# A gate prologue in three pieces of 256 columns, in a chunked recurrent-memory kernel with two mixture stages

### What is the reference?

```python
for t in range(S):
    m_new = np.maximum(f_gate[:, :, t] + m, i_gate[:, :, t])
    f_stab = np.exp(f_gate[:, :, t] + m - m_new)
    i_stab = np.exp(i_gate[:, :, t] - m_new)
    m = m_new
    C = f_stab[:, :, None, None] * C + i_stab[:, :, None, None] * np.einsum('bhd,bhe->bhde', vt, kt)
    n = f_stab[:, :, None] * n + i_stab[:, :, None] * kt
    h_tilde = np.einsum('bhde,bhe->bhd', C, qt)
    denom = np.maximum(np.abs(np.einsum('bhd,bhd->bh', n, qt)[:, :, None]), 1.0)
    y[:, :, t] = sigmoid(o_gate[:, :, t]) * h_tilde / denom
# x = y as (3072, 320)
logits = x @ phi                       # softmax over tokens: dispatch; over slots: combine
slot_out[e] = relu((dispatch.T @ x)[e] @ w1[e]) @ w2[e]
x = combine @ slot_out
return ((x @ w_a) * (x @ w_b)) @ w_out
```

### Which lines change?

Each operation of the prologue is done in three pieces of 256 columns (4 chunks, one block of a unit), the running maximum carried from piece to piece, and each piece has its own write to scratch and its own read for unit 0. The constant rows, which ScalarE and VectorE copied from the constants with a cast, come from two new inputs by DMA. The scratch of G has the chunk as its first index. ScalarE's first operation is a copy of one element, ahead of the constants. The order on the SyncE queue around the loop's start, TensorE's order ahead of the loop, and the places of the tanh of the output gates are others. The 16 transposes on TensorE ahead of the first exponents stand in one group.

```diff
+def exponent_rows(c):
+    left = np.tile(c[0:R_ALL, C_L:C_L + 128], (1, NCP))
+    right = np.tile(c[0:R_MASK + R_B, C_R:C_R + HU * L], (1, NCP))
+    return bf16_pairs(left), bf16_pairs(right)
...
-        scr_G = nc.dram_tensor("scratch_G", [3, HEADS, S], BF16).ap()
+        scr_G = nc.dram_tensor("scratch_G", [NC, 3, HEADS, L], BF16).ap()
...
+            def load_rows(r):
+                landed = ld_exp[1] if r else ld_piece[0]
+                sp.dma_start(LEw[r][0:R_ALL], lrows).then_inc(landed, 16)
+                sp.dma_start(REw[r][0:R_MASK + R_B], rrows).then_inc(landed, 16)
...
+            def load_G(r, u, pairs, landed):
+                rows = RE[r][L + R_B:R_ALL, pairs]
+                src = scr_G[:, :, u * HU:(u + 1) * HU].rearrange("(c a) k h t -> (a k) c (h t)", a=2)
+                sp.dma_start(rows, src[:, pairs]).then_inc(landed, 16)
+
+            def store_piece(k):
+
+                sp.wait_ge(parts_b, k + 1)
+                sp.dma_start(scr_b[:, :, SP_ * k:SP_ * k + SP_], PT[:, :, SP_ * k:SP_ * k + SP_]).then_inc(b_out, 16)
+                sp.wait_ge(parts_G, k + 1)
+                sp.dma_start(scr_G[CB * k:CB * k + CB].rearrange("c k h t -> h (c k) t"),
+                             PG[:, CB * k:CB * k + CB].rearrange("h c k t -> h (c k) t")).then_inc(G_out, 16)
+
+            def load_piece(k):
+
+                if k == 0:
+                    sp.wait_ge(ld_piece[0], 32)
+                sp.wait_ge(b_out, 16 * (k + 1))
+                sp.dma_start(piece(LE[0][L:L + 3 * HU], k), scr_b[0:HU, :, SP_ * k:SP_ * k + SP_].rearrange("h k s -> (h k) s")).then_inc(ld_piece[k], 16)
+                sp.wait_ge(G_out, 16 * (k + 1))
+                load_G(0, 0, slice(2 * k, 2 * k + 2), ld_piece[k])
...
             sp.wait_ge(ld_const, 16)
-            for n in range(3):
-                load_keys(n)
-                load_lower(n)
+            load_keys(0)
+            load_lower(0)
+            load_rows(0)
+            load_keys(1)
+            load_lower(1)
+            store_piece(0)
+            load_piece(0)
+            load_keys(2)
+            load_lower(2)
+            store_piece(1)
+            load_piece(1)
+            load_rows(1)
+            store_piece(2)
+            load_piece(2)
+            load_exponents(1)
+            load_keys(3)
+            load_lower(3)
             for part in range(2):
                 load_og(0, part)
...
-                if n in (5, 6, 8, 10, 14, 16):
-                    load_og(*((1, n - 5) if n < 8 else (2, (n - 8) // 2) if n < 14 else (3, (n - 14) // 2)))
+                if n in (4, 6, 8, 10, 14, 16):
+                    load_og(*((1, (n - 4) // 2) if n < 8 else (2, (n - 8) // 2) if n < 14 else (3, (n - 14) // 2)))
...
+            act.wait_ge(turn_zero, 1)
+            s.copy(nmrow[:, 0:1], psT[0][0:1, 0:1]).then_inc(eG_done, 1)
             act.wait_ge(ld_const, 16)
             load_upper(0)
-            left_rows(s.copy, 0)
-            right_rows(s.copy, 0).then_inc(rows_done, 1)
...
-            for u in range(2):
-                half_tanh(u)
-                sigmoid(u)
+            for k in range(NBLK):
+                act.wait_ge(G_done, k + 1)
+                s.copy(part_G(0, k), chunks(GB, k)).then_inc(cut_done, 1)
+                act.wait_ge(b_done, k + 1)
+                s.copy(piece(PT[:, 0], k), piece(GB, k, S)).then_inc(b_cut, 1)
+                act.wait_ge(R_done, k + 1)
+                s.copy(part_G(1, k), chunks(GR, k)).then_inc(cut_done, 1)
+                s.activation(piece(eG, k), piece(GB, k), ACT.Exp).then_inc(eG_done, 1)
+                act.wait_ge(b_left, k + 1)
+                s.copy(piece(PT[:, 1], k), piece(GR, k, S)).then_inc(b_cut, 1)
+                load_upper(k + 1)
+                if k == 1:
+                    spread(0)
...
+                if n in (3, NB - 2):
+                    half_tanh(n // NBLK - 1 if n == 3 else NU - 1)
+                elif n >= 5 and n % NBLK == 2 and n < NB - 2:
                     half_tanh(n // NBLK)
-                if n >= 7 and n % NBLK == 2:
-                    sigmoid(n // NBLK)
+                if n in (4, NB - 1):
+                    sigmoid(0 if n == 4 else NU - 1)
+                elif n >= 6 and n % NBLK == 0:
+                    sigmoid(n // NBLK - 1)
...
+            def running_max(k):
+
+                start = m_g[:, SP_ * k - 1:SP_ * k] if k else -1e30
+                v.tensor_tensor_scan(piece(m_g, k), piece(f_g, k), piece(i_g, k), start, ALU.add, ALU.max).then_inc(m_done, 1)
...
+            running_max(0)
             v_.wait_ge(m_done, 1)
...
+            forget_sums(0)
+            gate_parts(0)
+            for k in range(1, NBLK):
+                running_max(k)
+                middle(k - 1)
+                v_.wait_ge(m_done, k + 1)
+                forget_sums(k)
+                lowest(k - 1)
+                gate_parts(k)
+            middle(NBLK - 1)
...
             weights(0)
+            decays()
             state(0)
+            exponents_of_tokens()
...
             def exponents(n):
                 u, blk = n // NBLK, n % NBLK
-                if blk == 0:
-                    pe.wait_ge(ld_exp[u % 2], 16 * 3 * (u // 2 + 1))
+                if u == 0:
+                    pe.wait_ge(ld_piece[blk], 16 * 2 if blk else 16 * 4)
+                elif blk == 0:
+                    pe.wait_ge(ld_exp[u % 2], 16 * 2 * (u // 2) + (16 * 4 if u % 2 else 0))
...
-            keep_clock(psY, WARM // 2)
+            token_exponents(0)
+            scores(0)
+            token_exponents(1)
+            keep_clock(psY, WARM)
+            exponents(0)
+            token_exponents(2).then_inc(eG_t, 1)
             pe.wait_ge(dm_done, 1)
...
-            scores(0)
-            keep_clock(psY, WARM // 2)
-            exponents(0)
-            exponents(1)
+            mm(psT[1][:, 0:192], cs[0:HEADS, C_IND:C_IND + 128], dm.rearrange("r u c -> r (u c)")).then_inc(dcy_ps, 1)
             updates(0)
             for n in range(NB):
                 if n == 0:
                     inner(n)
+                    exponents(1)
```

More of the change, by code:

```diff
@@ L58 @@
 NT = B * NCP
+SP_ = S // NBLK
 WARM = 16
@@ L107, in constants, with bf16_pairs, build @@
     return c
-def build(nc, qT, kk, og, ig, fg, phi, w1, w2, wab, wo, cst, out):
+def bf16_pairs(x):
+    bits = x.astype(np.float32).view(np.uint32)
+    bits = ((bits + 0x7FFF + (bits >> 16 & 1)) >> 16).astype(np.uint16)
+    return np.ascontiguousarray(bits).view(np.float32)
+def exponent_rows(c):
+    left = np.tile(c[0:R_ALL, C_L:C_L + 128], (1, NCP))
+    right = np.tile(c[0:R_MASK + R_B, C_R:C_R + HU * L], (1, NCP))
+    return bf16_pairs(left), bf16_pairs(right)
+def build(nc, lrows, rrows, qT, kk, og, ig, fg, phi, w1, w2, wab, wo, cst, out):
     with ExitStack() as ctx:
@@ L187, in build @@
         vb = [view(take(2 * VB), 2 * VB).rearrange("r (a n) -> r a n", a=2) for _ in range(NV)]
-        LE = [view(take(S // 2), S // 2).bitcast(BF16) for _ in range(2)]
-        RE = [view(take(HU * S // 4), HU * S // 4).bitcast(BF16).rearrange("r (h c t) -> r h c t", h=HU, c=NCP)
-              for _ in range(2)]
+        LEw = [view(take(S // 2), S // 2) for _ in range(2)]
+        REw = [view(take(HU * S // 4), HU * S // 4) for _ in range(2)]
+        LE = [x.bitcast(BF16) for x in LEw]
+        RE = [x.bitcast(BF16).rearrange("r (c n) -> r c n", c=NCP) for x in REw]
         Wb = [view(take(512), 512).rearrange("r (c h t) -> r c h t", c=2, h=HU) for _ in range(2)]
@@ L206, in build @@
         GB, GR = gview(6, 2 * S), gview(8, 2 * S)
-        PT = gview(10, 3 * S).bitcast(BF16).rearrange("r (k n) -> r k n", k=3)
+        PT = gview(10, 3 * S)[:, 0:3 * S // 2].bitcast(BF16).rearrange("r (k n) -> r k n", k=3)
+        PG = gview(10, 3 * S)[:, 3 * S // 2:3 * S].bitcast(BF16).rearrange("r (c k t) -> r c k t", c=NC, k=3)
         t2_g = gview(14, S)
@@ L277, in build @@
         ld_exp = [sem(f"ld_exp{i}") for i in range(2)]
-        b_out, G_out, rows_done_1 = sem("b_out"), sem("G_out"), sem("rows_done_1")
+        ld_piece = [sem(f"ld_piece{k}") for k in range(NBLK)]
+        b_out, G_out = sem("b_out"), sem("G_out")
         b_done, b_cut, b_left = sem("b_done"), sem("b_cut"), sem("b_left")
@@ L282, in build @@
         m_done, cut_done, R_done = sem("m_done"), sem("cut_done"), sem("R_done")
-        G_done, eG_done, eG_t, eGt_done, dm_done, dcy_ps, dcy_done, rows_done = (
-            sem(n) for n in ("G_done", "eG_done", "eG_t", "eGt_done", "dm_done", "dcy_ps", "dcy_done", "rows_done"))
+        G_done, eG_done, eG_t, eGt_done, dm_done, dcy_ps = (
+            sem(n) for n in ("G_done", "eG_done", "eG_t", "eGt_done", "dm_done", "dcy_ps"))
         tanh_done = sem("tanh_done")
@@ L351, in out_ps, with piece, chunks, part_G @@
             return ps[[4, 5, 7][t % 3]]
[L353 to L363, removed]
+        def piece(x, k, base=0):
+            return x[:, base + SP_ * k:base + SP_ * k + SP_]
+        def chunks(x, k):
```

(100 more changed lines are left out.)

### Where does the old version spend its time?

How to read it: one execution, slowest core, us unless ns; L and a number is a source line. 1 busy time by engine, 2 the same in 40 slices (tenths; PEclk the granted TensorE clock), 3 DMA queues, 4 the chain that set the end, 5 groups by cost and what they waited for, 6 DMA issues and landing times.

```text
span 262.2 us, 7937 instructions
## 1 busy us (share of the span) xinstructions
PE 237.8 (91%) x3256; PEld 196.8 (75%) x3256; DVE 174.5 (67%) x453; ACT 112.2 (43%) x203; POOL 77.1 (29%) x114
## 2 busy tenths in 40 slices
PE   0188999789999899988999989999999999999995
PEld 0175999688998899876588355666677779999995
DVE  7881789777796878797287133667998766554450
ACT  0966244375664866563160032535500024444431
POOL 8222128363654747486014013310000000000000
PEclk9999999999999999999999999999999999999999
DMA  3975389887899787807999999930000002222222
GB/s 98 326 226 148 132 273 335 270 281 246 304 332 327 244 290 243 327 4 227 397 431 421 423 423 441 401 151 0 2 0 0 0 2 86 89 78 100 78 101 75
DMA packets 17251, 54.63 MB, mean 208 GB/s; under 512 B 3296, under 2 KB 6784, under 8 KB 16064
## 3 DMA queue, kind: packets, MB, share of 16 engines
q1 hardware_dynamic: 16016, 52.16, 54.7%
q10 hardware_dynamic: 1200, 1.97, 2.6%
HBM read 49.89 MB, written 4.23 MB: 206 GB/s over the span
## 4 chain that ended last, share of the span: by engine, by line
PE 82%; DVE 5%; ACT 4%; issue 3%; DMA 3%; SPq 1%; POOL 0%; ACTq 0%; DVEq 0%; POOLq 0%
PE ps L1055 72%; PE ps L1280 4%; PE ps L1150 3%; DMA small<-cst 2%; DMA scratch_G<-xTreg 1%; PE ps L1156 1%; PE ps L1286 1%; ACT freg L684 1%; DMA attn<-scratch_G 1%; ACT attn L361 1%; DVE attn L361 1%; PE ps L1222 1%; DVE attn L842 1%; DVE attn L857 1%; DVE attn L830 1%
## 5 line engine op out<-in xcount | busy, mean ns | idle before, releaser
L1055 PE MATMUL ps<-attn 40*64 40x41 f32 (+3 forms) x2016 | 83.9, 253 | 5.9 <-issue 3.9
L1055 PEld LDWEIGHTS ps<-attn 128*64 128x64 f32 (+2 forms) x2016 | 76.2, 138 | 14.6 <-issue 8.4
L830 DVE SCALAR_TENSOR_TENSOR attn<-attn,small,ps 128x41 f32<-128x41 f32 x176 | 31.5, 251 | 8.2 <-PE ps L1055 8.2
L555 POOL TENSOR_TENSOR attn<-attn 128x160 f32<-128x160 f32 x48 | 21.3, 465 | 47.0 <-issue 32.2
L665 ACT ACTIVATE attn<-ps 128x512 f32<-128x512 f32 x24 | 14.4, 599 | 38.1 <-PE ps L1055 38.0
L1055 PE MATMUL ps<-Whr,Phr 128*128 128x320 f32 x96 | 30.0, 313 | 0.0
L1055 PE MATMUL ps<-Wlr,Phr 128*128 128x320 f32 x96 | 29.7, 309 | 0.0
L1055 PE MATMUL ps<-Whr,Plr 128*128 128x320 f32 x96 | 29.7, 309 | 0.0
L1055 PE MATMUL ps<-woreg,tlow 128*128 128x320 f32 x96 | 26.3, 433 | 0.0
L1055 PEld LDWEIGHTS ps<-woreg,tlow 128*128 128x128 f32 x96 | 18.1, 190 | 7.8 <-issue 0.5
L1024 DVE TENSOR_TENSOR Plr<-tail,Phr 128x512 fp32r<-128x512 f32 x20 | 13.8, 691 | 13.0 <-ACT Phr L733 13.0
(11 more groups left out here) (166 smaller groups left out, 359.4 us busy)
## 6 DMA issues: line engine op xcount, KB each, us to landing
attn<-kk SPq DMA_DIRECT2D x24, 576.0 KB, 5.6
front<-w SPq DMA_DIRECT2D x10, 512.0 KB, 5.8
tail<-w SPq DMA_DIRECT2D x10, 512.0 KB, 8.6
xTreg<-w SPq DMA_DIRECT2D x4, 1280.0 KB, 14.7
xreg<-og SPq DMA_DIRECT2D x8, 480.0 KB, 7.0
xreg<-w SPq DMA_DIRECT2D x3, 1280.0 KB, 12.8
front<-wab SPq DMA_DIRECT2D x1, 3840.0 KB, 16.5
out<-tlow SPq DMA_DIRECT2D x24, 160.0 KB, 1.8
```

The costliest lines, as they stand in the source:

```text
L555: last = g.tensor_tensor(ksb[n % 2][:, c, 0:HU * D].rearrange("r (h e) -> r h e", h=HU), knb[n % NK][:, c], last_col[:, c].unsqueeze(2).to ...
L830: last = v.scalar_tensor_tensor(out=C[:, cc + 1, p], in0=C[:, cc, p], scalar=dcy[:, 2 * u + p, cc:cc + 1], in1=pUv[:, p, c, 0:VW], op0=ALU ...
L1055: return t_.matmul(o_, l_, r_, start=start, stop=stop)
```

### How fast was the old version?

| | before |
|---|---|
| median of 3 runs | 263.12 us (262.34 to 264.71) |
| the profiled execution | 263.99 us, span 262.2 us |
| granted TensorE clock | 1.00 |
| busy in the span | PE 237.8 us (91%), DVE 174.5 (67%), ACT 112.2 (43%), POOL 77.1 (29%) |
| a load of keys (576 KB), issue to landing | 5.6 us, median of 24 |
| chain that ended last | PE 82%, DVE 5%, ACT 4%, issue 3%, DMA 3% |

### Faster or slower?

The kernel now needs 3.4% more time.

The changed kernel takes 271.74 us (median of 6 runs, 269.98 to 274.45) beside 262.55 us of the kernel before: ratio 1.0345, 95% interval 1.029 to 1.040, so it is slower by 3.4%. Two of the six runs (274.28 and 274.45 us) fell in a slower state of the chip, and every ratio here compares the fast runs alone. The profiled execution took 271.81 us with a span of 270.0 us, 7.8 us more than before.

A forecast was written before the change was run, and what follows sets the result against it. The prediction took the kernel to be bound by latency where the change acts, the chain ahead of TensorE's first exponents. It summed -6 + 2.5 to about 3.6 us less, 259.5 us, range 255.5 to 264.0.

The forecast's parts named there:

- First exponents near 16 us instead of 22.2: Loop start: less arithmetic, no casts or table-load wait ahead of the first write let TensorE's exponents start about 6 us earlier.
- the first piece's parts at about 9 us: Prologue: first piece's parts ready at about 9 us, their write and read, behind keys and rows, at about 15.
- The third read lands near 25 us: SyncE queue: three pieces in sequence, each a 2.46 us write, 1.76 us read and about 1 us issue.
- A stall of 2 to 3 us in the early loop: Early loop: second unit's rows and block 3's keys arrive at about 29 to 30 us, wanted at 27.
- the share of 0.93 in the loop: Loop: DMA engines busy 0.93 at 303 GB/s, first output gates (0.96 MB) added, so lost lead is hardly made up.
- The rival that was named: Early loop starved by keys and gates behind round trips: 6 us gained, 9 lost, 266 us; slower by over 1%: 0.14.
- The sum as written, -6 + 2.5: Whole kernel: 6 us gained at the loop's start, 2.5 given back in the stall, stated as about 3.6 us less.

### Why was the prediction wrong?

**The main cause.** The kernel became slower because the constant rows come in by transfers of 82 and 76 rows, which occupy only a few of the 16 DMA engines, and the scratch writes queued behind them land only when those few are done. With nothing but the two transfers padded to 96 and 80 rows, the changed kernel took 264.85 us instead of 271.74 (ratio to the kernel before 1.0028 instead of 1.0345). Put into the kernel before, ahead of its scratch write, the odd transfers cost 1.7% and stretched that write from 2.5 to 6.82 us; the even ones, with more bytes, cost 0.6% and made it 2.9 us.

The traces agree: between 31 and 32 us, with TensorE waiting for the third piece, the DMA engines of the changed kernel are busy 0.13 of the time, as much as two of sixteen; in the kernel before with the odd transfers put in, the share stands at 0.26, four of sixteen, and then at 0.13. The Trainium skill, "DMA: Bandwidth & Descriptors", "Why a DMA increments its semaphore by 16 and not by 1" ("How many engines (k)"), states that a transfer from these queues takes the largest number of engines up to 16 that divides the slowest dimension of both sides, and the lowest-numbered ones. By that rule 82 rows run on 2 engines, 76 on 4, and 96 and 80 on 16; the steps of 0.26 and 0.13, and the times with odd and with padded rows, agree. An estimate from that page's split and the 52 GB/s that the changed kernel's trace shows at a share of 0.13 (31.0 to 31.4 us): the first two engines carry half of 123 KB and a quarter of 228 KB, 118 KB each, or about 4.7 us at 26 GB/s, beside the 4.3 us by which the write grew (6.82 - 2.5).

**Where the lost time lies.** Taken by ScalarE's exp of each block, the changed kernel is 2.1 us ahead of the kernel before at block 0, 3.7 behind at block 2, 6.0 at block 3 and 7.5 at block 5, and 7.8 at the end. The 5.8 us between block 0 and block 2 stand mostly in the 5.25 us wait for the third piece, whose write took 6.95 us. The 2.3 us from block 2 to block 3 fall in a stretch at half the granted clock (0.53 from 34 to 40 us), behind that idle time; a block took 5.46 us there instead of 3.18. The last 1.5 us are mostly the wait of 1.29 us for the queries of block 4.

**The steps, one by one.**
- First exponents near 16 us instead of 22.2, 6 us gained: they came at 20.11. This is the step that failed. The prediction put the first piece's parts at about 9 us and gave their write and read, "behind keys and rows on the same queue", 6 us together, with nothing for the shape of those rows; the write was issued at 9.70 us and alone took 8.56. With padded rows it took 4.64 us and the exponents started at 16.91, so the rest of the term, arithmetic and transposes, was sized about right.
- "The third read lands near 25 us": TensorE got it at 34.17 us. With padded rows it was 25.54. The same mis-sized term, a second time: the constant rows for the second unit's buffer stand right ahead of the third write.
- A stall of 2 to 3 us in the early loop, and the rest of the lead kept: wrong also without the odd shape. With padded rows the first exponents were 5.3 us ahead (16.91 against 22.21), yet the time was no better than before (ratio 1.0028). A stall of the forecast size did come (2.41 us for the queries of block 4), but ahead of it ScalarE waited 3.57 us for the output gates, and behind it the granted clock was 0.50: the exps went from 5.2 us ahead at block 3 to 1.45 behind at block 5. With block 4's inputs put first as well and the first tanh one block later, they were 4.5 us ahead at block 3, 2.9 at block 5, and 2.5 behind at block 6, and the time 264.07 us. The DMA engines were full by then (share 1.00 from 28 to 34 us and 1.04 from 34 to 40). My reading, which no run isolates, is that a loop that starts earlier only meets the queue earlier, waits (2.98 us), and pays again in granted clock (0.50 from 40 to 46 us). The prediction had the share of 0.93 in the loop and the gates that move into it, and drew from them only that a lost lead is hardly made up; it put no time on them.
- The rival that was named, keys and gates behind the round trips starve the early loop, 266 us: the loop did starve, but for the third piece first of all (5.25 us). With the rows padded, and keys and gates where they were, the time came back to 264.85 us; with block 4's inputs put ahead of the gates and the first tanh later, and the rows not padded, it stayed at 272.72 us.
- The sum as written, -6 + 2.5, is 3.5 us less and not 3.6; nothing hangs on it.

**What stays open.** How much of the unrealised gain of the padded kernel is due to the 0.96 MB of output gates that moved into the loop, and how much to the keys and queries themselves, was not isolated: a kernel with padded rows and the gates loaded ahead of the loop was not tried. Nor were the two row loads, ahead of the first and of the third write, padded one at a time. Why the granted clock fell in the changed kernel's waits and not in a wait of 4.82 us in the kernel before with the odd transfers put in is open too.

### What carries over to other kernels?

A transfer is not only its bytes: look at its outer dimension, and where a small transfer stands ahead of one on the critical path, try its rows padded to a multiple of 16, even at the price of more bytes. A low DMA share while everything waits for a DMA (here 0.13 to 0.20) is a reason to suspect work on a few engines. It isn't proof: from 33 to 34 us, with only the small reads from scratch under way, the share was 0.10 too, and it took the padded rows to tell. And before an earlier start is counted as a gain, ask whether the next stage's inputs can come earlier too; here about 5 us of lead at block 3 were gone by block 5 or 6.

### What did the runs show of the hardware that was not expected?

- 123 KB and 228 KB in 82 and 76 rows held up a write behind them by 4.3 us (6.82 against 2.5); 144 KB and 240 KB in 96 and 80 rows by 0.4 us (2.9 against 2.5).
- An idle TensorE of about 5 us (28.9 to 34.2) came with a granted clock of 0.50, the level of 1.2 GHz, from 33 us up to 39, though TensorE was busy from 34.2 on. The length of the idle time alone doesn't decide it: with padded rows a gap of 2.41 us (33.7 to 36.1) was enough for 0.50, up to about 41 us, while in the kernel before with the odd transfers put in a gap of 4.82 us (22.2 to 27.0) left the clock at 1.00. In the kernel before itself, whose longest wait inside the loop is 1.45 us, it is 1.00 throughout.
